# The second products of two feed-forward layers with g as the stationary operand, and the middle result through memory

### What is the reference?

```python
# x (4, 4096, 192), weight (8, 7): a causal 7-tap average along the sequence, taps = softmax(weight), one set per head of 24 channels
out = np.einsum('hk,bskhg->bshg', w, x_unf)        # then reshaped to (16384, 192)
# first layer, w_in (192, 2048), w_out (2048, 192)
h = x @ w_in
g = h - np.tanh(h)
x = g @ w_out
# second layer, with its own weights
h = np.maximum(x @ w_in, 0.0)
return (h * h @ w_out).astype(np.float32)
```

### What does the change do?

In both second products g becomes the stationary operand (64 hidden units by 128 tokens) and the weights move: 384 columns (hi and lo weights side by side) against `g_hi`, 192 columns (hi weights) against `g_lo`. `py` then holds tokens by channels, 128 tokens in each of its four banks. Two steps are one call: it goes over pairs of token chunks, and in each over four hidden blocks. The lo columns of `py` are copied by ScalarE and added to the hi columns by VectorE. The output of the second layer is stored from there in one transfer, without transposes. The middle result is written to memory by rows, read back in 32x32 squares and transposed on VectorE. At the start the squares of x are loaded by one queue, the first weights by another, and the convolution of the last 64 channels of the second tile is done on TensorE as that of the first tile was.

```diff
-                for i, (b, col, g_part) in enumerate(((0, 0, g_hi), (0, P, g_hi), (1, 0, g_hi), (1, P, g_hi),
-                                                      (0, 0, g_lo), (1, 0, g_lo))):
-                    f, toks = PER_STEP * j + b, slice(b * TILE, (b + 1) * TILE)
-                    mm_0 = nc.tensor.matmul(py[:, 0], w[low, f, col:col + P], g_part[low, s, toks],
-                                            start=first and i == 0, stop=final and i == 5)
-                    mm_1 = nc.tensor.matmul(py[:, 1], w[high, f, col:col + P], g_part[high, s, toks],
-                                            start=first and i == 0, stop=final and i == 5)
...
-                for i, (b, g_part) in enumerate(((0, g_hi), (1, g_hi), (0, g_lo), (1, g_lo))):
-                    f, toks = PER_STEP * j + b, slice(b * TILE, (b + 1) * TILE)
-                    mm_0 = nc.tensor.matmul(py[:, 2], w[low, f, 2 * P:2 * channels], g_part[low, s, toks],
-                                            start=first and i == 0, stop=final and i == 3)
-                    mm_1 = nc.tensor.matmul(py[:, 3], w[high, f, 2 * P:2 * channels], g_part[high, s, toks],
-                                            start=first and i == 0, stop=final and i == 3)
-                mm_0.then_inc(g_used, 1)
-                mm_1.then_inc(g_used, 1)
+                pe.wait_ge(g_lo_ready, n + 2)
+                w, parts = wout[layer], 3 * n
+                for i, (c_0, c_1) in enumerate(((0, 1), (2, 3), (1, 0), (3, 2))):
+                    opens = j == 0 and i < 2
...
+                    if before is not None and i < 2:
+                        pe.wait_ge(out_summed, 2 * before - 1 + i)
...
+                    elif i == 1:
+                        pe.wait_ge(g_used, 2 * n)
+                    else:
+                        pe.wait_ge(out_part, parts + (0, 0, 2, 4)[i])
+                    for f in range(PER_STEP * j, PER_STEP * (j + 2)):
+                        s, at = f // PER_STEP % G_BUFS, f % PER_STEP * TILE
+                        toks_0 = slice(at + c_0 * P, at + (c_0 + 1) * P)
+                        toks_1 = slice(at + c_1 * P, at + (c_1 + 1) * P)
+                        start, stop = opens and f == 0, i >= 2 and f == blocks - 1
+                        nc.tensor.matmul(py[:, c_0, 0:2 * channels], g_hi[low, s, toks_0], w[low, f, :],
+                                         start=start, stop=False)
+                        nc.tensor.matmul(py[:, c_1, 0:2 * channels], g_hi[high, s, toks_1], w[high, f, :],
+                                         start=start, stop=False)
+                        mm_0 = nc.tensor.matmul(py[:, c_0, 0:channels], g_lo[low, s, toks_0], w[low, f, 0:channels],
+                                                start=False, stop=stop)
+                        mm_1 = nc.tensor.matmul(py[:, c_1, 0:channels], g_lo[high, s, toks_1],
+                                                w[high, f, 0:channels], start=False, stop=stop)
+                    if i < 3:
+                        mm_0.then_inc(out_part, 1)
+                        mm_1.then_inc(out_part, 1)
+                mm_0.then_inc(g_used, 2)
+                mm_1.then_inc(g_used, 2)
...
+            def move_mid(t):
+                sp.wait_ge(out_summed, 2 * end_1(t))
+                sp.dma_start(mid_dram.rearrange("(c p) d -> p c d", p=P), mid_rows).then_inc(mid_stored, DMA)
+                sp.wait_ge(mid_stored, DMA * (t + 1))
+                for part in range(2):
+                    for k in range(P // SQUARE):
+                        channel = part * P + (k * SQUARE) % (REST if part else P)
+                        rows = mid_dram[:, channel:channel + SQUARE].rearrange("(s p) d -> p s d", p=SQUARE)
+                        dst = mid_squares(t)[k * SQUARE:(k + 1) * SQUARE, part]
+                        sp.dma_start(dst.rearrange("p (s d) -> p s d", d=SQUARE), rows).then_inc(mid_loaded, DMA)
...
             def store_y(t):
...
+                sp.wait_ge(out_summed, 2 * end_2(t))
+                rows = out[bass.ds(t * TILE, TILE), :].rearrange("(c p) d -> p c d", p=P)
+                sp.dma_start(rows, y_out).then_inc(y_stored, DMA)
...
+            def conv_rest(t):
+
+                pe.wait_ge(x_copied, (2, N_COPIED + 2)[t])
+                pe.wait_ge(x_turned, 2 * t + 2)
+                for k in range(taps):
+                    mm = nc.tensor.matmul(early_rest[t], taps_square[:, k, :], x_turn[:, 1, k:k + TILE],
+                                          start=k == 0, stop=k == taps - 1)
+                mm.then_inc(first_rest, 1)
...
+            conv_rest(0)
             first_of_hidden()
+            conv_rest(1)
...
+            def copy_low(steps_done, dst):
+                sc.wait_ge(out_part, 3 * steps_done)
+                copy(dst[:, 0:2, :], py[:, 0:2, channels:2 * channels], out_copied)
                 sc.wait_ge(g_used, 2 * steps_done)
+                copy(dst[:, 2:4, :], py[:, 2:4, channels:2 * channels], out_copied)
...
+            def sum_parts(end, rows, lows):
+                for c in (0, 2):
+                    ve.wait_ge(out_copied, 2 * end - 1 + c // 2)
+                    nc.vector.tensor_tensor(rows[:, c:c + 2, :], py[:, c:c + 2, 0:channels], lows[:, c:c + 2, :],
+                                            ALU.add).then_inc(out_summed, 1)
...
+            def turn_mid(t):
+                ve.wait_ge(mid_loaded, N_SQUARES * (t + 1))
                 for part in range(2):
+                    nc.vector.transpose(mid[:, part], mid_squares(t)[:, part]).then_inc(mid_ready, 1)
```

More of the change, by code:

```diff
@@ L134, in conv_ffn_ffn @@
         mid = sb("mid", [P, 2, TILE])
-        res, y_squares = raw_in[:, 0], raw_in[:, 1]
-        swaps = raw_out.rearrange("p a c d -> p (a c d)")
-        mid_swap, res_swap = swaps[:, 0:TILE], swaps[0:REST, TILE:2 * TILE]
+        mid_rows = mid.rearrange("p a t -> p (a t)")[:, 0:chunks * channels].rearrange("p (c d) -> p c d", c=chunks)
+        res_low, y_out = raw_out[:, 0], raw_out[:, 1]
+        mid_dram = nc.dram_tensor("mid_dram", (TILE, channels), F32, kind="Internal").ap()
         ph = ctx.enter_context(nc.psum_tensor("ph", [P, 2, PER_STEP, TILE], F32))
@@ L167, in conv_ffn_ffn @@
         in_split = sem("in_split")
-        out_main = sem("out_main")
         out_copied = sem("out_copied")
         out_summed = sem("out_summed")
-        mid_swapped = sem("mid_swapped")
+        mid_stored = sem("mid_stored")
+        mid_loaded = sem("mid_loaded")
         mid_ready = sem("mid_ready")
@@ L174, in conv_ffn_ffn @@
         mid_split = sem("mid_split")
-        res_swapped = sem("res_swapped")
-        res_ready = sem("res_ready")
-        y_turned = sem("y_turned")
+        out_part = sem("out_part")
         y_stored = sem("y_stored")
@@ L186, in conv_ffn_ffn, with mid_low, mid_squares @@
         g_used = sem("g_used")
+        assert tiles > 2
+        W_PARTS, N_SQUARES = 2, 2 * (P // SQUARE) * DMA
         N_COPIED, N_CONV, N_X = 4, 2 * (taps - 1), (P // SQUARE) * DMA
-        N_Y = channels // SQUARE * DMA
         low, high = slice(0, REST), slice(REST, P)
-        first_main, first_rest_sum, second_main = py[:, 0], py[:, 1], py[:, 2]
-        square, taps_square = g[:, 1, taps * P:(taps + 1) * P], g[:, 1, 0:taps * P].rearrange("p (k c) -> p k c", k=taps)
-        assert (taps + 1) * P == PER_STEP * TILE
+        early_main, early_rest = (py[:, 0], py[:, 2]), (py[:, 1], py[:, 3])
+        squares = mid.rearrange("p a (k c) -> p (a k) c", c=P)
+        square, taps_square = squares[:, taps], squares[:, 0:taps]
+        assert (taps + 1) * P == 2 * TILE
         def conv_before(t):
-            return 0 if isinstance(t, int) and t == 0 else N_CONV * t - (taps - 1)
+            return t * (taps - 1) if isinstance(t, int) and t < 2 else N_CONV * (t - 1)
         def copied_before(t):
             return 0 if isinstance(t, int) and t == 0 else N_COPIED * t - 1
-        def swap_of(t):
-            return conv[:, 1] if isinstance(t, int) and t == 0 else mid_swap
+        def mid_low(t):
+            if isinstance(t, int) and t == 0:
+                flat = conv.rearrange("p a t -> p (a t)")[:, 0:chunks * channels]
+                return flat.rearrange("p (c d) -> p c d", c=chunks)
+            return res_low
+        def mid_squares(t):
+            return conv if isinstance(t, int) and t == 0 else raw_in[:, 0]
         block = ctx.enter_context(nc.Block())
@@ L211, in load_square, with load_w_in @@
             queue.dma_start(dst, rows).then_inc(x_loaded[part], DMA)
+        def load_w_in(queue, n):
+            w_in, q, b = (w_in_1, w_in_2)[n // quarters], n % quarters, n % 2
+            cols = slice(q * q_cols, (q + 1) * q_cols)
+            queue.dma_start(raw_in[:, b, 0], w_in[0:P, cols]).then_inc(raw_in_loaded[b], DMA)
+            for half in (low, high):
+                queue.dma_start(raw_in[half, b, 1], w_in[P:channels, cols]).then_inc(raw_in_loaded[b], DMA)
         @block.sync
```

(189 more changed lines are left out.)

30 lines of the change are left out of this document (3 added, 27 removed).

### Where does the old version spend its time?

The page is one execution under the profiler, slowest core; times in us unless marked ns, Lnnn a source line. Parts: engine busy times, 40 slices in busy tenths (PEclk is TensorE's granted clock), DMA queues, the critical chain, the costliest instruction groups (busy, mean ns, idle before and its releaser), DMA issues.

```text
span 2309.2 us, 48350 instructions
## 1 busy us (share of the span) xinstructions
PE 2285.0 (99%) x19474; PEld 1839.4 (80%) x19474; DVE 1746.1 (76%) x1856; ACT 1319.5 (57%) x1607; POOL 63.8 (3%) x59
## 2 busy tenths in 40 slices
PE   7999999999999999999999999999999999999998
PEld 5788888888888888888888888888888888888887
DVE  7777787777777777777778777778777787777865
ACT  4556555555565555555655555555555555555554
POOL 7300000000000000000000000000000000000000
PEclk9999999999999999999999999999999999999999
DMA  6110000000000000000000000000000000000000
GB/s 139 27 17 12 5 16 16 16 16 0 16 16 16 16 4 12 16 16 16 14 2 16 16 16 16 0 16 16 16 16 7 9 16 16 16 16 0 7 8 15
DMA packets 243243, 37.11 MB, mean 16 GB/s; under 512 B 237072, under 2 KB 241168, under 8 KB 243216
## 3 DMA queue, kind: packets, MB, share of 16 engines
q1 hardware_dynamic: 241104, 36.47, 8.9%
q10 hardware_dynamic: 2112, 0.26, 0.1%
HBM read 24.12 MB, written 12.58 MB: 16 GB/s over the span
## 4 chain that ended last, share of the span: by engine, by line
PE 97%; DVE 2%; ACT 0%; DMA 0%; issue 0%; ACTq 0%; DVEq 0%
PE py L415 30%; PE ph L341 25%; PE ph L354 20%; PE py L428 20%; DVE g_lo L705 1%; DVE g L696 1%; PE py L417 0%; PE ph L343 0%; PE py L470 0%; PE ph L356 0%; PE py L430 0%; DMA x_squares<-in_x 0%; ACT g_hi L504 0%; ACT act L510 0%; DVE conv L748 0%
## 5 line engine op out<-in xcount | busy, mean ns | idle before, releaser
L510 ACT ACTIVATE act<-ph 128x1024 f32<-128x1024 f32 x512 | 520.9, 1018 | 634.2 <-PE ph L356 633.5
L705 DVE TENSOR_TENSOR g_lo<-g,g_hi 128x1024 fp32r<-128x1024 f32 x512 | 634.0, 1238 | 75.3 <-ACT g_hi L504 69.7
L417 PE MATMUL py<-g_hi,wout 64*128 64x512 f32 x2048 | 559.4, 392 | 0.0
L415 PE MATMUL py<-g_hi,wout 64*128 64x512 f32 x2048 | 559.3, 392 | 0.0
L698 DVE SCALAR_TENSOR_TENSOR g<-ph,act 128x1024 f32<-128x1024 f32 x256 | 312.3, 1220 | 236.3 <-ACT act L510 236.3
L415 PEld LDWEIGHTS py<-g_hi,wout 64*128 64x128 f32 x2048 | 378.8, 185 | 92.1
L696 DVE TENSOR_TENSOR g<-ph,act 128x1024 f32<-128x1024 f32 x256 | 312.1, 1219 | 176.6 <-ACT act L510 176.6
L504 ACT ACTIVATE g_hi<-g 128x1024 fp32r<-128x1024 f32 x256 | 271.5, 1061 | 273.6 <-DVE g L696 271.5
L417 PEld LDWEIGHTS py<-g_hi,wout 64*128 64x128 f32 x2048 | 378.9, 185 | 0.0
L341 PE MATMUL ph<-a_hi,win 64*128 64x512 f32 x1020 | 321.4, 395 | 7.4 <-DVE a_rest L717 4.1
L343 PE MATMUL ph<-a_hi,win 64*128 64x512 f32 x1020 | 321.4, 395 | 0.0
(11 more groups left out here) (121 smaller groups left out, 5383.2 us busy)
## 6 DMA issues: line engine op xcount, KB each, us to landing
x_squares<-in_x SPq DMA_DIRECT2D x252, 64.0 KB, 2.2
out_y<-raw_in SPq DMA_DIRECT2D x192, 64.0 KB, 1.8
raw_out<-in_moe_w_out SPq DMA_DIRECT2D x8, 384.0 KB, 4.6
raw_in<-in_moe_w_in SPq DMA_DIRECT2D x8, 256.0 KB, 3.3
raw_in<-in_moe_w_in SPq DMA_DIRECT2D x16, 128.0 KB, 4.1
x_squares<-in_x ACTq DMA_DIRECT2D x4, 64.0 KB, 4.1
taps_raw<-in_weight SPq DMA_DIRECT2D x1, 0.2 KB
```

The source lines that it names most:

```text
L415: mm_0 = nc.tensor.matmul(py[:, 0], w[low, f, col:col + P], g_part[low, s, toks], start=first and i == 0, stop=final and i == 5)
L417: mm_1 = nc.tensor.matmul(py[:, 1], w[high, f, col:col + P], g_part[high, s, toks], start=first and i == 0, stop=final and i == 5)
L510: nc.scalar.activation(act[:, j % 2], src, ACT.Relu if layer else ACT.Tanh).then_inc(act_ready, 1)
L705: nc.vector.tensor_tensor(g_lo[:, j % G_BUFS], g[:, j % 2], g_hi[:, j % G_BUFS].bitcast(F32), ALU.subtract).then_inc(g_lo_ready, 1)
```

### What were the times without the change?

| | |
|---|---|
| time, median of 3 runs | 2309.91 us (2309.77 to 2313.36) |
| the profiled execution, its own time | 2310.93 us |
| its span | 2309.2 us |
| granted TensorE clock, mean | 0.997 of full |
| TensorE matmuls busy | 2285.0 us, 99% (19,474) |
| TensorE weight loads busy | 1839.4 us, 80% (19,474) |
| VectorE busy | 1746.1 us, 76% |
| ScalarE busy | 1319.5 us, 57% |
| GpSimd busy | 63.8 us, 3% |
| DMA | 37.11 MB, 9% of the queues' time |

### What was predicted before the run?

The prediction took TensorE's pace to bound the kernel nearly everywhere. It summed 2310 - 28 (pace) + 14 (g_lo wait) - 3 (tail), with the start about even, to 2293 us, range 2200 to 2400 us.

### Faster or slower?

About level: a run takes 0.37% less time than it did.

| | before | after |
|---|---|---|
| time, median | 2310.35 us (2309.77 to 2313.36, 6 runs) | 2302.40 us (2301.75 to 2303.12, 6 runs) |
| ratio, 95% interval | | 0.9963 (0.9951 to 0.9976) |
| span of the profiled execution | 2309.2 us | 2301.2 us |
| matmuls | 19,474 | 25,632 |

The kernel became 8 us faster, 0.4%. The prediction named 2293 us, 17 us less: the direction was right, the size twice too large.

A forecast was written before the change was run, and what follows sets the result against it.

The forecast's parts named there:

- pace of the second products: Second product, two steps: 32 narrower pairs in 4.56 us in place of 20 in 4.67; 28 us less over 256 calls.
- both g_lo awaited at once: First matmul of a second-product call waits for g_lo of both steps: about 0.5 us exposed a tile, some 14 us in 30.
- seven extra matmuls at the start: Convolution matmuls added on TensorE at the start partly fill an idle stretch: about even.
- tail behind the last matmul: End of the kernel: the removed swap, its sum and two transposes shorten only the tail, by an estimated 3 us.
- What bounds the kernel: TensorE bounds nearly everywhere: matmuls are 97% of the chain of waits, half of that the second product.
- the rival in which the loads hide wholly: Second product: loads cost nothing beyond the columns, 0.263 us x 16, giving 2200 us; no chance of its own given.
- The strongest rival, a floor of 0.18 us: Second product: pairs no faster than the load's recorded 0.18 us, 5.76 us a call, 2590 us; slower overall had 0.42.
- The rival of a fixed 0.02 us for each pair: Second product: 0.02 us per pair beyond columns, narrow pair 0.13 us, 4.96 us a call, 2380 us; slower overall had 0.42.
- The path through memory: Middle result's way through memory: has three or four steps of 4.4 us and should stay hidden.

### Why was the prediction right in its direction and wrong in its size?

The prediction summed four terms to 17 us gained; 8 us were measured. By the traces (spans 2309.2 and 2301.2 us):

| term | forecast | measured |
|---|---|---|
| pace of the second products | -28 us | -27.3 us |
| both g_lo awaited at once | +14 us | +17.4 us |
| seven extra matmuls at the start | about 0 | +2.4 us |
| tail behind the last matmul | -3 us | -2.8 us |
| not attributed | | +2.3 us |
| sum | -17 us | -8.0 us |

**What bounds the kernel: right.** The prediction took TensorE's pace for the bound, and that pace set the time before and after. The pace gained 27 us, and a wait that the change brought in took back about 17: TensorE now waits at the start of each call of the second product for the remainders of g (`g_lo`) of both steps, in place of one after the other. That is the main reason why only 8 us came out, and one run shows it: with this wait put back in two, one for each step, the changed kernel took 2285.67 us in place of 2302.40, a ratio of 0.9892 (0.9877 to 0.9907) to the kernel before.

**The pace: right, to 1 us.** The prediction took 0.175 us for a pair of matmuls (two half-array matmuls side by side) of 384 columns and 0.11 us for a pair of 192, since the load behind it is longer than 0.088 us of columns, and so 4.56 us for 32 pairs. The starts of the matmuls show 0.285 us for the two together. First and second products of two steps fell from 8.867 to 8.760 us, 0.107 us in each of 256 calls. By columns alone it would have been 119 us; the load under each narrow matmul (0.11 against 0.088 us) keeps 92 of them, and the rival in which the loads hide wholly, 2200 us, falls with that. Two runs show that it is the load: with 128 in place of 192 columns moving in the narrow matmuls the kernel took 2307.84 us, no less, and with half as many stationary columns in three of four wide matmuls 2245.67 us. The Trainium skill ("TensorE: Matmul & The Clock Gate", section "LDWEIGHTS (loading the stationary operand)") puts a load at its stationary columns divided by 1.2 per ns, whatever the contraction; for 128 columns that is 107 ns, and the trace agrees with 0.11 us.

**The strongest rival, a floor of 0.18 us: wrong.** The prediction held 2590 us possible if a pair cannot follow faster than a load's recorded length. The loads after are still recorded at 0.18 us and follow each other at 0.11. So the recorded length is not what a load occupies; the distance between two loads bounds that.

**The rival of a fixed 0.02 us for each pair: wrong too.** A pair of 512 columns takes 0.233 us, 0.02 more than its columns at 2.4 GHz, and the prediction held 2380 us possible if each pair paid that, however narrow. Where the stationary columns were halved, a wide and a narrow pair together took 0.26 us. Their 576 columns at the pace of 0.233 us for 512 are 0.262 us; with a fixed 0.02 us for each pair they would be 0.28. So the excess goes with the columns, as the prediction's own sum had it.

**The joint wait: the right mechanism, sized too small.** This is the larger of the two terms that failed: +14 us forecast, +17.4 measured. The prediction saw one place in each tile where the second remainder of g ends 0.5 us behind the start of the second product, and counted 30 tiles. That place costs 0.51 us a tile, 0.41 ahead of the call and 0.10 in it. The rows that the prediction read give 0.54 us for it (998.84 less 998.30), which is 16 us in 30 tiles and not 14. And the wait acts outside of the steady tiles too: comparing the two traces block by block, the split wait gives back 14.9 us in 29 steady tiles, 1.5 us more in the first step pairs, where VectorE is behind, and 1.0 in the last tile. (A start 1.3 us earlier in the run with the split wait is left out of this sum: there the first convolution on TensorE was recorded at 7.65 us against 9.06, before any second product.) The medians differ by 16.7 us.

**The start, "about even": wrong, and the other term that failed.** Seven matmuls for the convolution of the second tile take 6.28 us of TensorE, from 24.53 to 30.8 us, in a gap that held 1.94 us of idle time. The first products behind them begin at 30.74 us, where they began at 26.21 before. With that convolution put back on VectorE they began at 26.66 us, and ran at a granted clock of 0.50 from 27.2 to 30.5 us; the clock gave 1.6 us of the 4.1 back. The last second product then began 2.4 us earlier, and the kernel took 2300.35 us in place of 2302.40 (ratios 0.9953 and 0.9963 to the kernel before, with overlapping intervals, so this size rests on the traces). The prediction put the term at nothing without pricing either side: the work is three times as long as the idle stretch.

**The tail: right.** From the start of the last matmul to the end of the span there were 7.3 us before and 4.4 after.

**The path through memory: right that it stays hidden.** The queues moved 66.56 MB in place of 37.11, and among TensorE's waits of the changed kernel none is on this path; a read of a square lands in 2.3 us.

2.3 us stay unattributed. In 0.3 of them the first products begin later (20.02 against 19.69 us). The first convolution ahead of them was recorded at 9.06 us against 8.81; with its code unchanged it took 7.65 to 9.18 us in the traces of the other runs, so this can be a difference between two executions and not the change. Another 0.3 us are lost ahead of the very last call, with the wait split too. The rest lies within the first 115 us, where single step pairs wait in both kernels, on different things. No run took these apart.

### What carries over to other kernels?

When matmuls are cut into narrower ones, price each by the larger of its moving columns and the load that has to fit under it, and take the load from the distance between two loads after a stall (0.11 us here) and not from its recorded length (0.18 us). When two steps are merged into one call, write down for each input when it is ready and when the merged call starts: a wait that moves ahead of work that did not need it is paid wherever the producer is late, and splitting it again gave 16.7 us here, twice what the whole change had given. Extra work put into an idle gap is free only up to the length of the gap: here 6.28 us of matmuls in a gap of 1.94 us cost 2.4 us, because a higher clock behind them gave part of it back.

### What did the runs show of the hardware?

- The stationary columns set a load's occupancy: 128 columns in 0.11 us, 64 columns in at most 0.09 us (there the 192 moving columns bound). The recorded lengths are 0.18 and 0.13 us.
- In these traces the load for the wide matmul starts with the narrow matmul before it, in the same half of the array (both at 1000.40 us), and the load for the narrow one 0.03 us behind the wide matmul (1000.51 and 1000.48 us). So a load runs under one matmul and no further ahead. That it does run under it shows in the pace: 512 columns at 2.4 GHz are 0.213 us and a load is 0.11, which would be 0.32 us one after the other, and a pair took 0.233. The Trainium skill ("TensorE: Matmul & The Clock Gate", section "The mechanism") says that a load is pulled ahead of matmuls in flight when its rows do not conflict or when it goes to a background weight buffer, and lists an overlap only for differing rows. Here the rows are the same and the load still overlaps, so against that "only" the measurement decides; whether a background buffer is the reason, no run here shows.
- A pair of 512 columns takes 0.233 us at full clock, 0.02 us over 512 / 2.4 GHz, and 0.42 to 0.43 us at a granted clock of 0.50, which is 512 / 1.2 GHz with nothing over. The excess at full clock goes with the columns (576 columns in 0.26 us where the loads were halved). What it is, no run here shows.
